# Sums of exponentials ahead of the low parts of k and q, and the gate's products one head later

## The edit

On POOL, the small addition to a tile's sums (`sums`, in head 3) moves in program order ahead of the low part of k (`k_low`), the sum of the next pair (`sum_pairs`) and the low part of q (`q_low`). On PE and ACT, the gate's logits of a tile move from head 7 of the tile after it to head 0 of the one behind that, for tiles 0 to 6; those of tile 7 stay where they were (the very last head), and those of tile 8 after the loop. The use of the two PSUM banks is numbered from the same function, so the rotation changes with it.

```diff
@@ -341,7 +341,9 @@
         def logit_piece(i):
 
             n, h = divmod(i, H)
-            return n - 1 if h == 7 and 0 < n < NT else None
+            if i == NH - 1:
+                return LAST - 1
+            return n - 2 if h == 0 and 1 < n < NT else None
 
@@ -609,14 +611,14 @@
                     max_parts(i - 1)
                 if i + 1 < NH:
                     less_greater(i + 1)
+                if h == 3 and 0 < n < NT:
+                    sums(n - 1)
                 for g in k_heads(i):
                     k_low(g)
                 if i + 2 < NH:
                     sum_pairs(i + 2)
                 if h == 3 and n < LAST:
                     q_low(n + 1)
-                if h == 3 and 0 < n < NT:
-                    sums(n - 1)
                 if h == 5 and 0 < n < NT:
                     normalise(n - 1)
```

## What the kernel has to compute

```python
scores = scale * np.matmul(q, k.transpose(0, 1, 3, 2))      # (2, 8, 576, 576), head size 64
kth = np.partition(scores, -32, axis=-1)[..., -32:-31]
scores = np.where(scores >= kth, scores, -1e9)
attn = np.exp(scores - scores.max(-1, keepdims=True))
attn = attn / (attn.sum(-1, keepdims=True) + 1e-9)
x = np.matmul(attn, v)                                      # as 1152 tokens x 512

logits = x @ w_gate                                         # 8 experts
expert_idx = np.argmax(logits, axis=1)
...                                                         # capacity 288 an expert
y = np.maximum(x_of_expert @ w1[e], 0) @ w2[e]              # 512 -> 1024 -> 512
x = gate_w * y

h = x @ w_in                                                # 512 -> 2048
g = (a0 + a1*h + a2*h**2 + a3*h**3) / (1 + |b0|*|h| + |b1|*h**2 + 1e-6)
out = g @ w_out
```

## Where the time went without the edit

| | before |
|---|---|
| median of 3 runs | 810.62 us |
| the profiled execution | 812.09 us, span 810.4 us |
| PE busy | 740.9 us (91%) |
| DVE busy | 658.5 us (81%) |
| ACT busy | 491.5 us (61%) |
| POOL busy | 359.8 us (44%) |
| granted PE clock, mean | 0.958 of full speed |
| DVE L737 (MAX8), x288 | 116.0 us, 445 ns each |
| DVE L739 (MATCH_REPLACE8), x216 | 94.8 us, 445 ns each |

### Profiler output for the unedited kernel

How to read it: one execution, slowest core, us unless ns; L and a number is a source line. 1 busy time by engine, 2 the same in 40 slices (tenths; PEclk the granted TensorE clock), 3 DMA queues, 4 the chain that set the end, 5 groups by cost and what they waited for, 6 DMA issues and landing times.

```text
span 810.4 us, 15534 instructions
## 1 busy us (share of the span) xinstructions
PE 740.9 (91%) x5370; PEld 693.6 (86%) x5370; DVE 658.5 (81%) x1664; ACT 491.5 (61%) x890; POOL 359.8 (44%) x531
## 2 busy tenths in 40 slices
PE   5899999999999999847999999999469999999997
PEld 4788888898888888737999999999459998898996
DVE  3999899999999999925667667676649988888885
ACT  6677666666667776433444444554537767767773
POOL 4646465554558784240000000000049678666764
PEclk8799999999999999967999999999869999999999
DMA  9740000600000203022567576676811002000001
GB/s 191 170 149 14 1 16 1 221 4 13 14 2 15 105 2 105 1 117 59 210 171 251 172 235 214 185 209 185 242 39 40 1 1 79 0 1 15 26 1 39
DMA packets 61978, 71.20 MB, mean 88 GB/s; under 512 B 21969, under 2 KB 41937, under 8 KB 61906
## 3 DMA queue, kind: packets, MB, share of 16 engines
q1 hardware_dynamic: 60466, 65.57, 27.6%
q0 software_dynamic: 1440, 4.72, 1.7%
HBM read 56.12 MB, written 14.16 MB: 87 GB/s over the span
## 4 chain that ended last, share of the span: by engine, by line
PE 63%; DVE 21%; issue 5%; DMA 4%; ACT 3%; POOL 3%; SPq 1%; DVEq 0%; ACTq 0%; POOLq 0%
PE bank L1398 16%; PE bank L1399 16%; PE bank L1400 16%; DVE best L737 7%; DVE pairs L739 5%; PE bank L1304 4%; PE bank L1280 2%; PE bank L1270 2%; DVE best L758 2%; DVE pairs L720 2%; DVE pairs L756 2%; DMA slots_out<-y_blocks 2%; PE bank L1287 1%; PE bank L1256 1%; DMA k_rows<-in_k 1%
## 5 line engine op out<-in xcount | busy, mean ns | idle before, releaser
L955 DVE RECIPROCAL r<-c 128x384 f32<-128x384 f32 x48 | 122.5, 2552 | 25.1 <-POOL c L676 24.9
L1026 ACT ACTIVATE probsT<-bank 96x768 f32<-96x768 f32 x72 | 58.1, 807 | 99.5 <-PE bank L1287 99.5
L737 DVE MAX8 best<-pairs 128x8 f32<-128x288 f32 x288 | 116.0, 445 | 0.0
L665 POOL DMA_INDIRECT x_rows<-slots_out,slot_index x9 | 11.2, 1240 | 225.4 <-DMA slots_out<-y_blocks 223.9
L1304 PE MATMUL bank<-v_rows,probsT 96*128 96x65 f32 (+1 forms) x960 | 106.4, 264 | 3.8 <-ACT probsT L1026 3.3
L1304 PEld LDWEIGHTS bank<-v_rows,probsT 96*128 96x128 f32 (+1 forms) x960 | 102.0, 181 | 8.5 <-ACT probsT L1026 7.3
L884 DVE TENSOR_TENSOR wl<-raw,wh 128x1024 fp32r<-128x1024 f32 x72 | 87.1, 1217 | 19.9 <-ACT wh L1120 19.9
L739 DVE MATCH_REPLACE8 pairs<-best,pairs 128x288 f32<-128x288 f32 x216 | 94.8, 445 | 0.0
L1134 ACT ACTIVATE hTh<-bank 128x288 fp32r<-128x288 f32 x64 | 26.4, 413 | 104.4 <-PE bank L1400 104.4
L1398 PE MATMUL bank<-xTh,wh 128*128 128x288 f32 x256 | 76.6, 299 | 13.0 <-DVE xTl L896 13.0
L575 POOL TENSOR_TENSOR pairs<-scores 128x288 int32<-128x288 int32 x72 | 57.6, 801 | 67.5 <-ACT scores L1012 67.4
(11 more groups left out here) (138 smaller groups left out, 2144.1 us busy)
## 6 DMA issues: line engine op xcount, KB each, us to landing
raw<-in_moe_w SPq DMA_DIRECT2D x16, 2048.0 KB, 8.8
slots_in<-zeros SPq DMA_DIRECT2D x18, 256.0 KB
slot_rows<-slots_in SPq DMA_DIRECT2D x32, 144.0 KB, 8.7
slots_out<-y_blocks SPq DMA_DIRECT2D x32, 144.0 KB, 8.1
raw<-in_moe_w_in SPq DMA_DIRECT2D x8, 512.0 KB, 8.0
v_rows<-in_v SPq DMA_DIRECT2D x16, 144.0 KB, 4.4
out_rows<-out_rows SPq DMA_DIRECT2D x9, 256.0 KB, 2.3
q_rows<-in_q SPq DMA_DIRECT2D x8, 256.0 KB, 3.1
```

What stands on the lines that cost most here:

```text
L737: ins = nc.vector.max(best, cur)
L955: nc.vector.reciprocal(rS[x][:], cS[x][:]).then_inc(s_d2, 1)
L1026: nc.scalar.activation(pT[x % 2][:], T_ps[0:KP, 0:KJ * P], ACT.Exp, scale=SCALE).then_inc(s_ex, 1)
```

## Expected

The prediction took VectorE to bound the attention stage, and PE the experts and last layer. From 810.6 us it took 1.5 for the sums and 0.4 for the moved products: 808.7 us, range 805.3 to 811.8.

## Timing with the edit

Run time stayed within half a per cent, down by 0.44%.

| | before | after |
|---|---|---|
| median of 9 runs | 810.62 us | 806.25 us (804.84 to 809.25) |
| ratio, 95% interval | | 0.9956 (0.9942 to 0.9969) |
| the profiled execution | 812.09 us | 809.16 us |
| its span | 810.4 us | 807.4 us |

Each profiled execution takes longer than its kernel's median, so the two traces are compared with each other and not with the medians. The changed kernel was run twice more, on other chips, each time in turn with the kernel before: 0.9966 (0.9953 to 0.9978) and 0.9960 (0.9948 to 0.9973). By the three ratios the change is worth about 3 to 4 us.

What follows compares the result with a forecast made beforehand.

Steps and rivals of the forecast that it cites:

- VectorE bounds the attention stage, and what it gains there reaches the end one for one.: Attention stage, 60 to 345 us: VectorE has nearly no idle time; its gains pass to the end about one for one.
- The sums ahead of the low parts remove the 1.5 us for which VectorE waited on POOL.: POOL in tiles 1 and 2: the tiny sum, put ahead of the low parts, ends VectorE's wait; credited 1.5 us.
- The moved products are worth 0.4 us: PE, eight short passes (1.03 us a tile) moved to the next tile's first head: credited 0.4 of 3.6 us.
- Low-clock stretches may shift and are not surely removed.: PE in the attention stage: moving the products can shift a low-clock stretch, not surely remove it; 0.4 us credited.
- The strongest way to the other side: Second heads' scores: products wait there, VectorE loses 0.5 to 1 us in most tiles, 813.5 us; no own chance given.

## Looking back

### Why the prediction was right, and what it had too small

The forecast was 808.7 us, between 805.3 and 811.8, most likely within 0.5% of before. Measured were 806.25 against 810.62 us, a ratio of 0.9956 (0.9942 to 0.9969). The gain was 4.4 us by these medians and 2.8 to 3.2 us by the ratios of two repetitions, where 1.9 was forecast. The main cause: VectorE sets the pace of the attention stage, and its waits there fell from 5.1 us (3.6 for scores, 1.5 for the sums) to 1.6 us in the traces. Both parts of the change contribute. By medians of one group of runs (before 810.76 us) the moved sums gained 1.2 us alone and 1.4 on top of the moved products, and the products 1.8 alone and 1.9 on top of the sums; which part brought more is not settled, as the intervals of the two overlap. Part of the agreement is the width of the range, 6.5 us for a forecast of 1.9.

- *VectorE bounds the attention stage, and what it gains there reaches the end one for one.* Right. The stage ended 3.4 us sooner in the traces and the rest of the span was 466.6 us before and 467.0 after.
- *The sums ahead of the low parts remove the 1.5 us for which VectorE waited on POOL.* Right in kind, and about right in size. The small addition starts at 104.45 us in place of 108.74, in front of the low part of k, and the wait is gone from the trace. With this part alone the kernel took 809.56 us against 810.76, ratio 0.9989 (0.9977 to 1.0001), which just includes no gain; with it on top of the moved products 807.63 us against 809.01. The Trainium skill, "Trainium Architecture — The Big Picture", section "Inside one NeuronCore", says that every engine has its own instruction stream and is coupled to the others through semaphores; the trace agrees, since an addition of 0.25 us stood behind 3.1 us of unrelated work (1.01, 0.79 and 1.28) ahead of it on its own engine, and VectorE waited for it.
- *The moved products are worth 0.4 us: nothing for their place, because they do the same work behind the same pause in tile 2, and 0.4 of the 3.6 us of waits for scores, because a low-clock stretch may shift.* This is the term that was mis-sized. With this part alone the kernel took 809.01 us against 810.76, ratio 0.9976 (0.9964 to 0.9988): 1.8 to 1.9 us. The premise held: in tile 2 PE still waits 0.59 us for the bank. What it left out is what stands around the products. In head 7 of tile 1 they stand ahead of the scores for tile 2's second head, and VectorE is late there by 0.73 us at full clock and by 2.16 us at low clock (one trace each; in a third, where the sums came still later, by 1.36 us at full clock); with the products in head 0 it is on time in every trace. And there were two such pauses before (at 88.17 and 127.82 us), of which the move removes the second. With only tile 0's products moved the kernel was as fast as with all of them (807.19 and 807.46 us side by side), so most of the gain is at this first place; differences of half a microsecond are not resolved.
- *Low-clock stretches may shift and are not surely removed.* Right. The granted clock is at 1.0 (2.4 GHz) or falls to 0.5 (1.2 GHz) for some microseconds. Between 60 and 340 us, over all fourteen traces of this study, a low stretch followed 5 of the 12 single products of tiles 0 to 6 that stood behind a pause of 0.59 us, 2 of the 7 that were formed twice without a pause, 2 of the 4 pauses of over 1 us that a wait for the sums left, none of the 79 single products behind no pause or one of 0.16 us, and none of 141 pauses of 0.5 to 1.0 us without products. It comes in some executions and not in others at the same place. In two traces of the changed kernel, with it and without, VectorE was late by 1.05 and 0.68 us against 0.00 and 0.23 in two heads of tile 2, 1.5 us in all. Filling the pause in front of the products with more work on PE gave 806.34 and 806.30 us, the second beside the changed kernel at 807.46, which fits a part of the pause in this but doesn't prove it, as the intervals overlap. The Trainium skill, "TensorE: Matmul & The Clock Gate", section "What's actually happening", says that the half-rate clock is the default and that activity of the array releases it. The traces agree behind the attention stage of the kernel before, where PE was busy for 2.1 of the 4 us from 352 us on and the granted clock was 0.50. Inside the stage it fell although the profile counts PE as busy nearly all the time: ahead of seven of the nine falls stood eight or sixteen passes of 8 columns, 1.03 or 1.90 us. Why it falls at one such place and not at another stays open.
- *The strongest way to the other side: products in front of the scores of the second heads, with longer low stretches, 813.5 us.* It did not happen. The gap did move by one head, to tile 2's head 2, 1.17 us when the clock is low, but it replaces one of 2.16 us. The price of this case does not follow from its own terms: 0.5 to 1 us in seven tiles is 3.5 to 7 us, less 1.5 gives 812.6 to 816.1, and 4 to 5 us more than 810.6 is not 813.5; nor was it inside the range. That the products are not free was shown by forming them twice over in head 1: ratio 0.9993 against 0.9948.

What stays open: how the gain divides between the two parts (the trace with the sums alone, in which no low clock came, reached the end of the attention stage at 340.36 us, the one with both, in which it came once, at 340.42); how much of the spread between executions is low clock; and how the 4.5 us that an operation of 0.83 us ahead of the sums in two tiles cost divide, of which the traces show 2. Some of the spread has nothing to do with the change: VectorE was late by 0.58 to 1.22 us in the first tile in eight of fourteen traces, those in which the granted clock from 28 to 32 us was 0.65 to 0.86, and by at most 0.21 us in the other six.

### What to carry to other kernels

When one engine sets the pace and others feed it, look at every small result that it waits for, and ask what unrelated work stands ahead of it in its maker's program order: an addition of 0.25 us held VectorE up for 1.0 us, and after a delay elsewhere for 2.28. Spread side work over the heads where the helping engines have room: moving groups of products of 1.03 us out of a crowded head was worth 1.8 to 1.9 us, at least as much as removing the wait that the profile named, and the head after that, where they need not wait for a PSUM bank, was as good or better (ratio 0.9948 against 0.9956 to 0.9966, intervals overlapping). Before calling a move of work from one head to another worth nothing, ask whose scores it stands ahead of. And where a gap comes right behind a stretch of low PE clock, look for a pause or very narrow matmuls some microseconds ahead of it, and compare several executions before building on one: here one program showed such a stretch in two traces of three.

### What the runs showed of the hardware that was not expected

The profiler's duration of one and the same VectorE operation differs from execution to execution without the time between starts following it. The page of the changed kernel has MAX8 at 547 ns; the page of the same program in its third trace has

```profile
L739 DVE MAX8 best<-pairs 128x8 f32<-128x288 f32 x288 | 115.8, 444 | 0.0
```

and both traces have the same distance between starts, 4.40 us a head. The recorded durations overlap, so a mean that is 23% longer cost nothing; the distance between starts was the number to compare. In the fourteen traces that mean lies between 442 and 566 ns.

One POOL operation of 0.83 us in each of two tiles cost 4.5 us, and 6 us of narrow matmuls on an engine that is not the bottleneck (16.2 us of them in place of 9.9) cost 3.6 us by the ratios. The waits for the sums and for scores that the traces name hold less than half of either (1.6 us more for the sums, 0.1 for scores; 1.7 us more for scores).
